# Two more tiles' router logits on VectorE, low parts on GpSimd, ranks of three tiles at once

### Which function is being tuned?

```python
x = attention(q, k, v)                     # 1152 x 512
p = domain_probs / (domain_probs.sum(-1, keepdims=True) + 1e-9)
out = sum(p[:, e:e+1] * (np.maximum(x @ w1[e], 0) @ w2[e]) for e in range(4))   # F = 1024

x = out                                    # routed part
do_compute = x @ w_skip > 0
xc = x[do_compute]
logits = xc @ w_gate                       # 8 experts
e_idx = argmax(logits); gate_w = softmax(logits)[e_idx]
for e in range(8):
    mask = e_idx == e
    y[mask] = gate_w[mask] * (np.maximum(xc[mask] @ w1[e], 0) @ w2[e])
out[do_compute] = xc + y
```

### Which lines change?

VectorE now makes the logits of tiles 0 to 6 and TensorE those of 7 and 8. Ranks are made for tiles 0 to 2 and 3 to 5 in one pair of products each, and singly for 6, 7 and 8. The routed expert 0's first layer is loaded early (into `raw_b`) and split in the last dense expert's first chunk; expert 1's first layer is loaded into `raw_third` once the dense first layer is over, ScalarE makes its high parts beside the last chunk, and GpSimd its low parts, between its scatters. The buffers and the order of the following weight loads move accordingly.

```diff
--- before.py
+++ after.py
@@ -74,6 +74,17 @@
                 at[Y0 + 1 + 4 * i] = [("weights", 1, i)]
         return at
 
+    def last_weight_pieces(c):
+        at = {}
+        if c == 0:
+            for i in range(KC):
+                at[i] = [("weights", 0, KC + i)]
+                at[Y0 + 3 * i] = [("routed_weights", 0, i)]
+        if c == CHUNKS - 1:
+            for i in range(KC):
+                at[Y0 + 3 * i] = [("routed_weights", 1, i)]
+        return at
+
 
 
 
@@ -104,19 +115,25 @@
 
 
     LATE = NT - 3
-    DOTS = NT - 4
+    DOTS = NT - 2
     TAIL = [("early_rows", range(0, 3)), ("route", "turn", NT - 1), ("early_rows", range(3, 4)), ("route", "logits", NT - 1)]
     TAIL += [("take", LATE), ("fill", 1), ("route", "rank", NT - 1), ("take", LATE + 1), ("count",), ("take", NT - 1)]
     TAIL += [("fill", 3)]
     MATCHES = NT - LATE
 
+    RANKED = [CT, CT, 1, 1, 1]
+
+    def ranked(t):
+        n = next(i for i in range(len(RANKED)) if t < sum(RANKED[:i + 1]))
+        return n, slice(t + 1 - RANKED[n], t + 1)
+
     EXTRA = [(0, 1), (2,), (3,), (4,), (5,), (6, 7)]
     EXTRA_FIRST = [(), (4,), (5,), (6,), (7,), ()]
     CONSTANTS = 16
     BLANKS = 16
 
     def beside_last(c):
-        at = weight_pieces(c, False)
+        at = last_weight_pieces(c)
 
         def put(pos, *what):
             at.setdefault(pos, []).append(("route",) + what)
@@ -128,52 +145,35 @@
 
         y1, y2 = Y0 + FC, Y0 + 2 * FC
         if c == 0:
-
-            for i in range(KC):
-                at.setdefault(Y0 + 3 * i, []).append(("weights", 2, i))
             dots(0, 0, *range(y1, y1 + E2 + 1))
             put(y2 + 2, "logits", 0)
-            put(y2 + 6, "rank", 0)
             dots(1, 0, *range(y2 + 4, y2 + 8))
         if c == 1:
             dots(1, 4, 0, 0, 1, 1, 2)
             put(3, "logits", 1)
             dots(2, 0, 4, 4, 5, 5, 6, 6, 7, 7, Y0)
-            put(6, "rank", 1)
             put(Y0 + 2, "logits", 2)
             put(Y0 + 6, "rank", 2)
             dots(3, 0, *range(y1, y1 + E2 + 1))
             put(y2 + 2, "logits", 3)
-            put(y2 + 6, "rank", 3)
             dots(4, 0, *range(y2 + 3, y2 + 8))
         if c == 2:
             dots(4, 5, 0, 0, 1, 1)
-            put(1, "turn", DOTS)
             put(2, "logits", 4)
-            put(4, "rank", 4)
-            put(4, "logits", DOTS)
-            put(6, "rank", DOTS)
-            put(y1 + 1, "turn", LATE)
-            put(y2 + 1, "logits", LATE)
+            dots(5, 0, 3, 3, 4, 4, 5, 5, 6, 6, 7)
+            put(Y0, "logits", 5)
+            put(Y0 + 4, "rank", 5)
+            dots(LATE, 0, y1, *range(y1, y2))
+            put(y2, "logits", LATE)
             put(y2 + 1, "turn", LATE + 1)
-            put(y2 + 4, "rank", LATE)
-            at[y2 + 4].append(("match", LATE))
-            put(y2 + 4, "logits", LATE + 1)
+            put(y2 + 3, "rank", LATE)
+            at[y2 + 3].append(("match", LATE))
+            put(y2 + 3, "logits", LATE + 1)
             put(y2 + 6, "rank", LATE + 1)
         return at
 
-    def w1_order(g):
-
-
-
-        if isinstance(g, int) and E1 <= g <= E1 + 1:
-            n = 2 * E1 + 1 - g
-            return n, 2 * E1 + n - E1 - 1
-        return g, g * 2
-
-    def w2_order(g):
-
-        return g, 2 * E1 + 1 if isinstance(g, int) and g == E1 else g * 2 + 1
+    def first_routed(g):
+        return isinstance(g, int) and g == E1
 
     with ExitStack() as ctx:
         def sb(name, shape, dt=F32, scope=ctx):
...
@@ -424,7 +423,7 @@
             weights(w2, 1, (w1_split, 1))
 
             sp.wait_ge(xt_split, NPAIR)
-            weights(u1, 1, ring=raw_b, landed=third_landed)
+            weights(u1, 0, ring=raw_b, landed=third_landed)
 
             sp.wait_ge(xg_clear, 2)
             blank = x_sorted.rearrange("(p n) c -> p n c", p=P)
@@ -445,24 +444,22 @@
             for t in range(2 * CT):
                 store(t)
 
+            sp.wait_ge(h_ready, E1 * CHUNKS * FC + MORE_BLOCKS)
+            weights(u1, 1, ring=raw_third, landed=third_landed)
+            store(2 * CT)
+
             sp.wait_ge(top_ready, DOTS)
-            weights(u1, 0)
-
-            sp.wait_ge(h_ready, E1 * CHUNKS * FC + MORE_BLOCKS)
-            weights(u2, 1, pieces=(0, 1), ring=raw_third, landed=third_landed)
-            weights(u2, 0, (w1_split, E1 + 1), pieces=(0,))
-            weights(u2, 1, pieces=(2, 3), ring=raw_third, landed=third_landed)
-            weights(u2, 0, (w1_split, E1 + 1), pieces=(1,))
-            store(2 * CT)
-            weights(u2, 0, (w1_split, E1 + 1), pieces=(2,))
+            weights(u2, 0)
             store(2 * CT + 1)
-            weights(u2, 0, (w1_split, E1 + 1), pieces=(3,))
             store(2 * CT + 2)
-            weights(u1, 2, (w2_split, E1))
+            for i in range(KC):
+                weights(u1, 2, (w2_split, E1), pieces=(i,))
+                weights(u2, 1, (w1_split, E1 + 1), pieces=(i,), ring=raw_third, landed=third_landed)
 
             sp.wait_ge(listed, 16 * NT)
             sp.wait_ge(out_stored, 16 * NT)
             sp.wait_ge(xs_ready, 1)
+            sp.wait_ge(xg_landed, 16)
             weights(u2, 2, ring=raw_more, landed=more_landed)
             with sp.Fori(3, E2) as e:
                 weights(u1, e, (w1_split, e + (E1 - 1)))
@@ -532,6 +529,15 @@
                     own = slice(n * F // QUARTERS, (n + 1) * F // QUARTERS)
                     last = g.tensor_tensor(lo[:, own], raw[:, j, own], hi[:, own].bitcast(F32), ALU.subtract)
                 last.then_inc(split, 1)
+            def second_low(j):
+
+                pool.wait_ge(w1_hi_done, (E1 + 1) * KC + j + 1)
+                for n in range(QUARTERS):
+                    own = slice(n * F // QUARTERS, (n + 1) * F // QUARTERS)
+                    last = g.tensor_tensor(w1_lo[0][:, j, own], raw_third[:, j, own], w1_hi[0][:, j, own].bitcast(F32),
+                                           ALU.subtract)
+                last.then_inc(w1_split, 1)
+
             pool.wait_ge(rows_blank, 16 * -(-(ROWS // P) // BLANKS))
             for t in range(NT):
                 pool.wait_ge(dest_ready, t + 1)
@@ -542,7 +548,11 @@
 
                     pool.wait_ge(listed, 16 * LATE)
                     pool.dma_start(xg[:], x_sorted[0:P, :]).then_inc(early_landed, 16)
+                    second_low(0)
+                    second_low(1)
                     pool.wait_ge(early_landed, 16)
+                if t == LATE or t == LATE + 1:
+                    second_low(t - LATE + 2)
 
             nth = pool.alloc_register("nth")
             later = pool.alloc_register("later")
@@ -655,22 +665,25 @@
             def copy(dst, src):
                 return a.activation(dst, src, ACT.Copy)
 
-            def weights_hi(g_no, i, which, streamed=False):
+            def weights_hi(g_no, i, which, streamed=None):
 
                 j = i % KC
                 ring, landed = raw, raw_landed
                 if i < KC:
-                    h = g_no + E1 if streamed else w1_order(g_no)[1]
-                    if isinstance(g_no, int) and g_no == E1 + 1:
+                    h = g_no * 2
+                    if first_routed(g_no):
                         ring, landed, h = raw_b, third_landed, 0
+                    elif isinstance(g_no, int) and g_no == E1 + 1:
+                        ring, landed, h = raw_third, third_landed, 1
+                    elif streamed is not None:
+                        h = g_no + (E1 - 1)
                     dst, done = w1_hi[which][:, j, :], w1_hi_done
                 else:
-                    if streamed:
-                        ring, landed, h = raw_more, more_landed, g_no - (E1 + 2)
-                    elif isinstance(g_no, int) and g_no == E1 + 1:
-                        ring, landed, h = raw_third, third_landed, 1
-                    else:
-                        h = w2_order(g_no)[1]
+                    h = g_no * 2 + 1
+                    if first_routed(g_no):
+                        h = 2 * E1
+                    elif streamed is not None:
+                        ring, landed, h = (raw_more, more_landed, g_no - (E1 + 2)) if streamed else (raw_third, third_landed, 2)
                     dst, done = w2_hi[which][:, 2 * j:2 * j + 2, :].rearrange("p j d -> p (j d)"), w2_hi_done
                 act.wait_ge(landed[j], h * 16 + 16)
                 copy(dst, ring[:, j, :]).then_inc(done, 1)
@@ -740,6 +753,8 @@
                         scores(*what[1:])
                     elif what[0] == "first_weights":
                         weights_hi(0, what[1], 0)
+                    elif what[0] == "routed_weights":
+                        weights_hi(E1 + what[1], what[2], 1 - what[1])
                     elif what[0] == "weights":
                         weights_hi(e + what[1], what[2], what[1] // 2)
                     elif what[0] == "route":
@@ -791,7 +806,7 @@
                     if not more:
                         return
```

(64 more changed lines are left out.)

### What does the profiler show before the change?

One profiled execution on the slowest core, in us unless ns is written; L12 is line 12 of the kernel. 1 busy time (PEld: TensorE's weight loads), 2 busy tenths in 40 slices (PEclk: granted clock), 3 DMA queues, 4 the chain that ended last, 5 costly groups with the idle time before them and its releaser, 6 DMA issues.

```text
span 620.1 us, 9623 instructions
## 1 busy us (share of the span) xinstructions
PE 610.5 (98%) x3371; PEld 543.8 (88%) x3372; DVE 319.4 (51%) x845; ACT 241.3 (39%) x513; POOL 76.2 (12%) x119
## 2 busy tenths in 40 slices
PE   8999999999999999999999999999999999999996
PEld 7889999898989898998989898989888888888885
DVE  5576556524512124331213359898567744771591
ACT  5765545422401014220103152202435754773681
POOL 6660000000000000000000000010112322231211
PEclk9999999999999999999999999999999999999999
DMA  8734133105999998330000431012767858594451
GB/s 280 240 116 123 49 106 119 54 1 180 291 241 246 239 269 253 100 103 0 0 0 0 135 136 52 34 57 100 262 234 262 259 155 275 184 361 107 134 180 23
DMA packets 48388, 92.38 MB, mean 149 GB/s; under 512 B 13105, under 2 KB 13617, under 8 KB 48224
## 3 DMA queue, kind: packets, MB, share of 16 engines
q1 hardware_dynamic: 44304, 84.51, 44.4%
q0 software_dynamic: 3376, 7.26, 4.7%
q10 hardware_dynamic: 672, 0.15, 0.1%
HBM read 66.24 MB, written 27.08 MB: 150 GB/s over the span
## 4 chain that ended last, share of the span: by engine, by line
PE 95%; DMA 1%; ACT 1%; DVE 1%; SPq 1%; issue 1%; POOL 0%; POOLq 0%; DVEq 0%; ACTq 0%
PE ps_y L1285 32%; PE ps_h L1285 31%; PE ps_y L1374 11%; PE ps_h L1374 11%; PE ps_o L1226 2%; PE ps_s L1178 2%; PE ps_s L1389 2%; PE ps_h L1309 1%; DMA raw<-w 1%; PE ps_t L1196 1%; PE ps_t L1363 1%; PE ps_s L1262 1%; ACT prob L682 0%; SPq L359 0%; PE ps_o L1351 0%
## 5 line engine op out<-in xcount | busy, mean ns | idle before, releaser
L755 ACT ACTIVATE ht_hi<-ps_h 128x384 fp32r<-128x384 f32 (+1 forms) x104 | 48.5, 467 | 234.5 <-PE ps_h L1285 227.6
L1285 PE MATMUL ps_h<-xt_hi,w_hi_a 128*128 128x384 f32 (+1 forms) x400 | 130.8, 327 | 0.0
L1285 PE MATMUL ps_h<-xt_hi,w_lo_a 128*128 128x384 f32 (+1 forms) x400 | 129.5, 324 | 0.0
L1285 PE MATMUL ps_h<-xt_lo,w_hi_a 128*128 128x384 f32 (+1 forms) x400 | 129.4, 323 | 0.0
L1285 PE MATMUL ps_y<-w_hi_a,ht_hi 128*128 128x512 f32 x288 | 114.5, 398 | 0.0
L1285 PE MATMUL ps_y<-w_hi_a,ht_lo 128*128 128x512 f32 x288 | 112.6, 391 | 0.0
L1285 PE MATMUL ps_y<-w_lo_a,ht_hi 128*128 128x512 f32 x288 | 112.4, 390 | 0.0
L1024 DVE SCALAR_TENSOR_TENSOR ht_lo<-ps_h,ht_hi 128x384 fp32r<-128x384 f32 (+1 forms) x104 | 54.7, 526 | 104.1 <-ACT ht_hi L755 103.7
L1285 PEld LDWEIGHTS ps_h<-xt_hi,w_hi_a 128*128 128x128 f32 x400 | 75.4, 188 | 0.6 <-DVE ht_lo L1024 0.2
L1285 PEld LDWEIGHTS ps_h<-xt_lo,w_hi_a 128*128 128x128 f32 x400 | 75.4, 188 | 0.4
L1285 PEld LDWEIGHTS ps_h<-xt_hi,w_lo_a 128*128 128x128 f32 x400 | 75.3, 188 | 0.0
(11 more groups left out here) (188 smaller groups left out, 845.2 us busy)
## 6 DMA issues: line engine op xcount, KB each, us to landing
x_sorted<-xg SPq DMA_DIRECT2D x4, 4112.0 KB, 47.6
raw<-w SPq DMA_DIRECT2D x32, 512.0 KB, 4.7
raw<-u SPq DMA_DIRECT2D x32, 512.0 KB, 5.3
x<-u SPq DMA_DIRECT2D x24, 512.0 KB, 6.1
vt<-v SPq DMA_DIRECT2D x17, 256.0 KB, 3.0
xg<-x_sorted POOLq DMA_DIRECT2D x12, 257.0 KB, 5.2
kt<-k SPq DMA_DIRECT2D x8, 384.0 KB, 4.1
x_sorted<-xg SPq DMA_DIRECT2D x1, 2313.0 KB, 44.7
```

What stands on the lines that cost most here:

```text
L755: a.activation(ht_hi[:, pos, 0:P * tiles], ps_h[:, pos % 2, 0:P * tiles], ACT.Relu).then_inc(h_hi_done, 1)
L1285: ins = mm(dst, hi_lo[l], rhs_hi_lo[r], start=(first and n == 0), stop=(last and n == 2))
```

### How long did it take before?

| | before |
|---|---|
| time, median of 3 (lowest to highest) | 621.69 us (621.64 to 621.82) |
| the profiled execution's own time, its span | 621.69 us, 620.1 us |
| busy: TensorE, VectorE, ScalarE, GpSimd | 98%, 51%, 39%, 12% |
| TensorE's share of the chain that ended last | 95% |
| granted clock, mean | 0.998 |
| last dense product ends, first slot's products begin, second slot's begin | 459.76, 466.87, 479.56 us |
| GpSimd issues the scatter of tile 8, the load of the second slot's rows | 466.24, 470.15 us |

### What was expected?

TensorE was taken to bound the kernel in the last dense expert: 621.7 - 3.0 (less work) + 1.0 (tile 7's turn) + 0.5 (second-slot entry and weights) = 620.2 us, range 618.2 to 622.8 us.

### Did it help?

Change in run time: +1.5%.

The kernel after the change took 631.24 us (median of 4, 629.72 to 631.77) against 621.66 us before on the same chip: a ratio of 1.0153, 95% interval 1.014 to 1.0166. It is slower by 9.6 us.

The account below looks back on a forecast made before the run.

Parts of the forecast that it names:

- TensorE does less: Last dense expert: two tiles' turns and logits save 2.5 us, four pairs of rank products 0.5 us, about 3.0 us together.
- The turn of tile 7 waits for VectorE's dots of tile 6 and the eviction behind them: Last dense expert: VectorE's nine dots need 6.2 us against TensorE's 5.5 us per tile, plus eviction; about 1 us lost.
- GpSimd's subtractions only make its scatters late: Entry to second slot: sixteen quarters, 11.7 us, in line with scatters; last scatter issued 2 to 4 us later relative to TensorE.
- Weights queued behind expert 2's: First slot: expert 1's second layer needs 5.3 us to land; ScalarE waits before the slot's second half; 0.5 us put on this.
- The strongest way to the other side: Weight pieces and late last scatter hold ScalarE and second slot's rows 4 us or more beyond TensorE: about 622.7 us.

### Why was the prediction wrong?

Tiles are 128 tokens each; a slot is 128 rows of one routed expert, and the first slot follows the last dense product. The main cause of the loss of 9.6 us is GpSimd's sixteen subtractions for expert 1's first-layer low parts: while they run, short operations of VectorE for which TensorE waits are held up. With them cut to one column of 1024 the kernel took 622.52 us instead of 631.24 us, 8.7 us less, and VectorE's choice of a tile's expert took its usual 0.3 us.

- **TensorE does less: the mechanism was right, the size a little small.** The forecast was 3.0 us, from two tiles' turns and logits and four pairs of rank products. Already at the start of the last chunk's second layer TensorE was 2.4 us ahead (437.76 against 440.19 us). With the subtractions cut to one column it finished the dense part 2.9 us sooner than before, in spite of a 0.86 us wait, so some 3.8 us were saved.
- **The turn of tile 7 waits for VectorE's dots of tile 6 and the eviction behind them: right.** Forecast about 1 us, measured 0.84 us. Part of it came by a way that wasn't named. VectorE stood idle for 1.61 us until 442.91 us, waiting for ScalarE's exponentials of tile 5; ScalarE did them only behind a high part whose weights had been issued at 437.77 us and landed 3.67 us later. So tile 6's eviction (443.93 us) and its dots began late, by an estimated 0.5 us, from the end of that tile's last product at about 443.4 us.
- **GpSimd's subtractions only make its scatters late: this is the step that failed.** They were priced as 11.7 us of an idle engine's time, which would issue the last scatter 2 to 4 us later relative to TensorE; this and the late weight pieces were put at 0.5 us together. What was not asked is what they do to VectorE: that term was put at nothing. The choice of tile 6's expert went from 0.29 to 5.70 us and ended with the eighth subtraction in a row; TensorE waited 4.36 us for it before the tile's ranks. After that it ran at half clock (0.50 of 2.4 GHz granted): nine dense products took 4.04 us, the next three 1.50 and the logits products before them 1.30, where with the subtractions nearly gone, at full clock, they took 2.15, 0.80 and 0.90: together 3.0 us. VectorE's operations between the last dense product and the first slot were held too, and that stretch grew from 7.0 to 8.3 us. The wait, the slow clock and this stretch add up to 8.7 us. Having GpSimd wait for each subtraction before the next let VectorE in (the choice 1.20 us, the early rows 6.4 us sooner), yet the kernel still took 628.72 us: GpSimd's last scatter then stood behind the subtractions, and, with the weight order put back as well (628.68 us), TensorE waited 5.02 us for the second slot's rows in the profiled execution, where it waited 2.28 us with the subtractions nearly gone. So the lateness of scatters that the prediction named exists, but only once VectorE is no longer held so long. In the changed kernel it didn't arise: TensorE was held up just as much, the last scatter went out 0.4 us before the first slot's products, as before (472.61 and 473.00 us, against 466.24 and 466.62 us), and TensorE waited for no rows there.
- **Weights queued behind expert 2's: right in kind, too small.** Expert 1's second layer was issued behind expert 2's first; this shared the same 0.5 us. Loading expert 1's second layer first, with nothing else changed, took 3.1 us off (628.14 us), and the first slot went from 15.9 to 13.0 us. ScalarE waits for each piece in the middle of the slot's own steps, so its wait was TensorE's (1.16 and 1.62 us of waits, nearly all of the 2.9 us by which the first slot was longer than before).
- **The strongest way to the other side** was put at 622.7 us, from 4 us for weights and rows alone. That sum leaves out the 1 us of tile 7's turn, with which it is 623.7 us, and it lacked the hold on VectorE and the clock.

With the subtractions nearly gone and the weight order put back the kernel took 620.94 us; with expert 2's first-layer pieces also held until the second slot's rows had landed, 619.12 us, a ratio of 0.9965 (0.9953 to 0.9978). So fewer router products on TensorE are worth about 2.2 us (0.35%) as long as the subtractions cost nothing; a place for them that costs nothing no run here shows.

The Trainium skill bears on this in "SBUF — State Buffer", section "SBUF: two separate sides": VectorE and GpSimd share one pair of ports, which is locked by the one that comes first for its whole instruction when VectorE has two SBUF inputs (and GpSimd reads SBUF) or runs in a mode that uses both ports. The trace agrees on the kind. With the subtractions one at a time, a 128x8 product and a 128x8 sum of two SBUF tensors took 0.68 and 0.58 us instead of 0.16 and 0.17, and the choice 1.20 instead of 0.29; beside the same subtractions a 128x8 product with one operand in PSUM and a 128x8 search of one SBUF tensor kept their 0.17 and 0.16 us. Size is not what decides: in the changed kernel a 128x1 sum of two SBUF tensors took 0.62 us instead of 0.16. Whether the choice ran in a mode that uses both ports no trace shows. On the length the measurement differs and decides: the hold lasted for eight instructions, 5.5 us, not for one.

### What carries over to other kernels?

Work given to an idle GpSimd is free only if no short VectorE operation on TensorE's path falls into it, and if no DMA that GpSimd must issue soon stands behind it: price it against both before counting the engine as idle. When small and large transfers share the queues at a hand-over between stages, see which one the next stage needs first, and issue the others after it (worth 1.8 us here). A long wait on a full-speed TensorE can have a second price, the slow clock behind it: here 4.4 us of waiting drew 3.0 us more, while a wait of 0.84 us just before was followed by products at their full speed.

### What was not expected of the hardware?

- VectorE was held through a whole run of GpSimd's subtractions (5.70 us against 0.29 us), and let in after the first when GpSimd waited after each. But later in the same kernel, with four in a run and no waits, operations came in between them too: one of usually 0.16 us took 2.00 us and ended before the fourth, and a choice took 0.53 us. The profile also has the choice of 5.70 us start 0.17 us before the first subtraction, and the one of 1.20 us start 0.40 us before it, while GpSimd was issuing a load. What starts and what ends a hold wasn't found.
- From the issue of the last scatter to that of the load that waits for it to land it took 3.9 us before, 3.8 us in the changed kernel, and 5.2 to 8.2 us in the six others. Weight pieces were on their way beside it there. Holding four of them back took 1 us off (7.5 to 6.5 us), so the runs show them to be a part of it at most; the rest stays open.
